# A negated rounding moves to GpSimd, and three weight splits move ahead in a fused attention and two-layer kernel

## The diff under test

Every negated rounding is done by GpSimd, at the head of its slot, ahead of the square; the square itself now waits only for g of two slots before. ScalarE and VectorE lose theirs. ScalarE's two wout1 splits go into the prologue, ahead of the four aw_hi copies, and wait there for the load of wout1; GpSimd's wout1 split goes to the end of its prologue. ScalarE's win2_hi goes from slot 6 to slot 0. GpSimd's win2_lo goes from slot 7, in one instruction, to slots 1 and 2, in two halves that wait for u of the same slot.

```diff
@@ tensor
-                    pe.wait_ge(*neg_made(tile, first, j, LAG_OUT1))
+                    pe.wait_ge(gneg_ready, at(1 - LAG_OUT1))
@@ scalar, prologue
+            act.wait_ge(wout1_landed, 16)
+            nc.scalar.activation(wout1_hi[:], wout1_odd, ACT.Copy).then_inc(wout1_hi_ready, 1)
+            act.wait_ge(wout1_hi_ready, 1)
+            nc.scalar.activation(wout1_neg_hi[:], wout1_hi[:].bitcast(F32), ACT.Copy, scale=-1.0).then_inc(wout1_neg_hi_ready, 1)
             for c in range(4):
                 act.wait_ge(aw_ready, c + 1)
@@ scalar, slot
-                if runs(first, LAG_NEG) and neg_by_scalar(first, j):
-                    act.wait_ge(g_ready, at(1 - LAG_NEG))
...
-                if first == W1_SPLIT_SLOT:
-                    act.wait_ge(wout1_landed, 16)
...
-                if first == 6:
+                if first == 0:
                     act.wait_ge(win2_landed, 16)
                     nc.scalar.activation(win2_hi[:], w_in2_sb[:], ACT.Copy).then_inc(win2_hi_ready, 1)
@@ vector, slot
-                if runs(first, LAG_NEG) and not neg_by_scalar(first, j):
...
-                    nc.vector.tensor_scalar(g_neg[:, gb, :], ubuf[:, (j - LAG_NEG) % U_BUFS, 1, :], -1.0, None,
-                                            ALU.mult).then_inc(gneg_ready[0], 1)
@@ gpsimd
             q_rest(1)
+            pool.wait_ge(wout1_hi_ready, 1)
+            nc.gpsimd.tensor_tensor(wout1_neg_lo[:], wout1_hi[:].bitcast(F32), wout1_odd, ALU.subtract).then_inc(wout1_neg_lo_ready, 1)
...
+                if runs(first, LAG_NEG):
+                    gb = (j - LAG_NEG) % G_BUFS
+                    if first >= LAG_NEG + G_BUFS:
+                        pool.wait_ge(out1_done, at(1 - LAG_NEG - G_BUFS))
+                    pool.wait_ge(g_ready, at(1 - LAG_NEG))
+                    pool.sem_inc(neg_begun, 1)
+                    nc.gpsimd.tensor_scalar(g_neg[:, gb, :], ubuf[:, (j - LAG_NEG) % U_BUFS, 1, :], -1.0, None,
+                                            ALU.mult).then_inc(gneg_ready, 1)
                 if runs(first, LAG_SQ):
                     r = rbuf[:, (j - LAG_SQ) % R_BUFS]
                     pool.wait_ge(relu_ready, at(1 - LAG_SQ))
                     if first <= SLOTS:
-                        if neg_by_scalar(first, j):
-                            pool.wait_ge(g_ready, at(-1))
-                        else:
-                            pool.wait_ge(*neg_made(tile, first, j, LAG_NEG))
+                        pool.wait_ge(g_ready, at(-1))
                     nc.gpsimd.tensor_tensor(r, r, r, ALU.mult).then_inc(sq_ready, 1)
+                if W2_SPLIT_SLOT <= first < W2_SPLIT_SLOT + 2:
+                    half = slice((first - W2_SPLIT_SLOT) * FF // 2, (first - W2_SPLIT_SLOT + 1) * FF // 2)
+                    pool.wait_ge(win2_hi_ready, 1)
+                    pool.wait_ge(u_ready, at(1))
+                    nc.gpsimd.tensor_tensor(win2_lo[:, half], w_in2_sb[:, half], win2_hi[:, half].bitcast(F32),
+                                            ALU.subtract).then_inc(win2_lo_ready, 1)
...
-                if first == W1_SPLIT_SLOT:
...
-                if first == 7:
-                    pool.wait_ge(win2_hi_ready, 1)
-                    nc.gpsimd.tensor_tensor(win2_lo[:], w_in2_sb[:], win2_hi[:].bitcast(F32), ALU.subtract).then_inc(win2_lo_ready, 1)
```

More of the change, by code:

```diff
@@ L75 @@
 COLSUM_SLOT = LAG_HID2 - 8
-NEG_ALONE = 12
 BODY = 2 * PAIRS
@@ L85 @@
 G_BUFS = 4
-W1_SPLIT_SLOT = 2
+W2_SPLIT_SLOT = 1
 WORK = (U_BUFS + Y_BUFS + Q_BUFS + R_BUFS) * 2 * TILE
@@ L218, in build @@
         ln_ready, inv_ready, g_ready, out1_done = sem("ln_ready"), sem("inv_ready"), sem("g_ready"), sem("out1_done")
-        gneg_ready, lo_begun = [sem("gneg_by_vector"), sem("gneg_by_scalar")], sem("lo_begun")
+        gneg_ready, lo_begun = sem("gneg_ready"), sem("lo_begun")
+        neg_begun = sem("neg_begun")
         g_copied = [sem(f"g_copied{i}") for i in range(G_BUFS)]
@@ L262, in ring_count @@
             return tile(lag, 0) * (16 * PAIRS // G_BUFS) + 16 * ((j - lag) % PAIRS // G_BUFS + 1)
[L264 to L275, removed]
         def runs(first, lag):
@@ L355, in slot @@
                     gb = (j - LAG_NEG) % G_BUFS
-                    sp.wait_ge(*neg_made(tile, first, j, LAG_NEG))
+                    sp.wait_ge(gneg_ready, at(1 - LAG_NEG))
                     sp.dma_start(g_lo[:, gb, :].bitcast(F32), ubuf[:, (j - LAG_NEG) % U_BUFS, 1, :]).then_inc(g_copied[gb], 16)
@@ L515, in slot @@
                     pe.wait_ge(win2_hi_ready, 1)
-                    pe.wait_ge(win2_lo_ready, 1)
+                    pe.wait_ge(win2_lo_ready, 2)
                     pe.wait_ge(qs_copied, Q_STEPS)
@@ L663, in slot @@
                     q_copy(first)
-                if first == W1_SPLIT_SLOT:
-                    act.wait_ge(wout1_landed, 16)
-                    nc.scalar.activation(wout1_hi[:], wout1_odd, ACT.Copy).then_inc(wout1_hi_ready, 1)
-                    act.wait_ge(wout1_hi_ready, 1)
-                    nc.scalar.activation(wout1_neg_hi[:], wout1_hi[:].bitcast(F32), ACT.Copy, scale=-1.0).then_inc(wout1_neg_hi_ready, 1)
-                if first == 6:
+                if first == 0:
                     act.wait_ge(win2_landed, 16)
@@ L886, in slot @@
                     q_rest(tile(0, 2))
-                if first == W1_SPLIT_SLOT:
-                    pool.wait_ge(wout1_hi_ready, 1)
-                    nc.gpsimd.tensor_tensor(wout1_neg_lo[:], wout1_hi[:].bitcast(F32), wout1_odd, ALU.subtract).then_inc(wout1_neg_lo_ready, 1)
-                if first == 7:
-                    pool.wait_ge(win2_hi_ready, 1)
-                    nc.gpsimd.tensor_tensor(win2_lo[:], w_in2_sb[:], win2_hi[:].bitcast(F32), ALU.subtract).then_inc(win2_lo_ready, 1)
                 if runs(first, LAG_OUT1) and last_of_tile(j, LAG_OUT1):
```

## The program it belongs to

```python
def _attn_ref(q, k, v, agents):              # q, k, v: 12480 x 128; agents: 49 x 128
    a2k = sm(agents, k)                      # softmax over 12480 keys
    agent_v = a2k @ v                        # 49 x 128
    q2a = sm(q, agents)                      # softmax over 49 agents
    return q2a @ agent_v
def _moe_ref(x, w_in, w_out, a, b):          # 128 -> 2048 -> 128
    h = x @ w_in
    P = a[0] + a[1]*h + a[2]*h*h + a[3]*h*h*h
    Q = 1.0 + abs(b[0])*abs(h) + abs(b[1])*h*h
    return (P / (Q + 1e-06)) @ w_out
def _moe2_ref(x, w_in, w_out, s, b):         # 128 -> 2048 -> 128
    r = maximum(x @ w_in, 0.0)
    return (s * (r*r) + b) @ w_out
```

## Where the time went without the edit

| | |
|---|---|
| measured, median of 3 runs | 1215.57 us (1214.53 to 1215.62) |
| the profiled execution | 1216.22 us, span 1214.1 us |
| TensorE matmul busy | 1183.7 us (97%) |
| ScalarE busy | 1086.4 us (89%) |
| VectorE busy | 1068.9 us (88%) |
| GpSimd busy | 647.8 us (53%) |
| chain that ended last | PE 89%, DVE 4%, ACT 3%, issue 2%, DMA 1% |

### Its profile

How to read it: one execution, slowest core, us unless ns; L and a number is a source line. 1 busy time by engine, 2 the same in 40 slices (tenths; PEclk the granted TensorE clock), 3 DMA queues, 4 the chain that set the end, 5 groups by cost and what they waited for, 6 DMA issues and landing times.

```text
span 1214.1 us, 15864 instructions
## 1 busy us (share of the span) xinstructions
PE 1183.7 (97%) x4609; PEld 806.2 (66%) x4609; DVE 1068.9 (88%) x1131; ACT 1086.4 (89%) x1337; POOL 647.8 (53%) x508
## 2 busy tenths in 40 slices
PE   8877899999999999999999999999999999999998
PEld 3666666666666666666666666666666666666665
DVE  2698999999999999999999999999999999999940
ACT  4497999999999999999999999999999999999963
POOL 0022465566556556655655565565566556556565
PEclk9888999999999999999999999999999999999999
DMA  8954434334433433343343343334333433433430
GB/s 303 346 149 118 98 94 105 96 100 98 98 99 96 105 97 98 97 97 100 95 105 97 98 97 97 98 96 105 96 98 97 97 97 97 105 97 98 98 82 16
DMA packets 68803, 132.41 MB, mean 109 GB/s; under 512 B 7784, under 2 KB 64936, under 8 KB 66856
## 3 DMA queue, kind: packets, MB, share of 16 engines
q0 software_dynamic: 29952, 51.13, 23.8%
q1 hardware_dynamic: 38824, 80.95, 17.9%
HBM read 23.42 MB, written 6.39 MB: 25 GB/s over the span
## 4 chain that ended last, share of the span: by engine, by line
PE 89%; DVE 4%; ACT 3%; issue 2%; DMA 1%; POOL 0%; SPq 0%; ACTq 0%; DVEq 0%; POOLq 0%
PE acc L552 27%; PE acc L494 13%; PE hid L524 7%; PE hid L525 7%; PE hid L526 7%; PE hid L478 7%; PE hid L479 7%; PE acc L499 4%; PE acc L497 3%; PE acc L496 3%; PE acc L412 1%; DVE work L832 1%; PE hid L388 1%; ACT work L631 1%; DVE work L814 1%
## 5 line engine op out<-in xcount | busy, mean ns | idle before, releaser
L876 POOL TENSOR_TENSOR work<-work 128x960 f32<-128x960 f32 x208 | 371.5, 1786 | 183.9 <-DVE work L832 91.6
L552 PE MATMUL acc<-work,wout_sb 128*128 128x480 f32 x832 | 368.3, 565 | 0.0
L881 POOL DMA_DIRECT2D g_lo<-g_neg x208 | 182.7, 879 | 328.0 <-DMA g_lo<-work 314.3
L802 DVE TENSOR_TENSOR work<-work,hid 128x960 f32<-128x960 f32 x208 | 239.0, 1149 | 40.4 <-ACT work L631 37.3
L832 DVE SCALAR_TENSOR_TENSOR work<-work,coef 128x960 f32<-128x960 f32 x208 | 257.4, 1237 | 16.2 <-ACT work L659 16.2
L814 DVE SCALAR_TENSOR_TENSOR work<-work,coef_den 128x960 f32<-128x960 f32 x208 | 263.3, 1266 | 0.0
L807 DVE SCALAR_TENSOR_TENSOR work<-work,coef,hid 128x960 f32<-128x960 f32 x208 | 252.5, 1214 | 6.5
L656 ACT ACTIVATE work<-hid 128x960 f32<-128x960 f32 x208 | 205.2, 987 | 43.1 <-PE hid L526 42.9
L478 PE MATMUL hid<-q_att,aw_hi 113*128 113x480 f32 x416 | 224.1, 539 | 6.6 <-DVE work L807 6.6
L552 PEld LDWEIGHTS acc<-work,wout_sb 128*128 128x128 f32 x832 | 157.0, 189 | 102.4 <-issue 89.0
L631 ACT ACTIVATE work<-hid,coef 128x960 f32<-128x960 f32 x208 | 224.9, 1081 | 0.0
(11 more groups left out here) (103 smaller groups left out, 1161.8 us busy)
## 6 DMA issues: line engine op xcount, KB each, us to landing
g_lo<-work SPq DMA_DIRECT2D x208, 240.0 KB, 2.2
g_lo<-g_neg POOLq DMA_DIRECT2D x208, 240.0 KB, 3.2
outT<-y_out SPq DMA_DIRECT2D x26, 240.0 KB, 2.0
work<-v SPq DMA_DIRECT2D x6, 1024.0 KB, 6.9
work<-qT SPq DMA_DIRECT2D x12, 480.0 KB, 3.8
work<-kT SPq DMA_DIRECT2D x5, 1024.0 KB, 5.3
w_in_sb<-w_in SPq DMA_DIRECT2D x2, 1024.0 KB, 12.8
wout_sb<-w_out SPq DMA_DIRECT2D x2, 1024.0 KB, 10.2
```

The costliest lines, as they stand in the source:

```text
L552: mm = nc.tensor.matmul(acc2[:, 0:TILE], wout2_sb[:, 2 * po + c, :], rbuf[:, (j - LAG_OUT2) % R_BUFS, c, :], start=(po == 0 and c == 0), s ...
L802: nc.vector.tensor_tensor(u, u, h, ALU.mult).then_inc(v_ready, 1)
L876: nc.gpsimd.tensor_tensor(r, r, r, ALU.mult).then_inc(sq_ready, 1)
```

## Measured

New time over old: 1.0815, so slower.

The changed kernel takes 1315.17 us (median of 4 runs, 1313.01 to 1317.24) against 1215.43 us for the kernel before in the same comparison: ratio 1.0815, 95% interval 1.0794 to 1.0835. It is 8.2% slower, where a gain of about 0.9% was forecast.

The account below looks back on a forecast made before the run. TensorE was taken to bound the even middle, VectorE and ScalarE the first 13 slots. Stalls of 10.0 us, minus 1, plus 2 for ScalarE's shed roundings gave about 11 us gain: forecast 1204.5 us, range 1200 to 1212.

Parts of the forecast that it names:

- TensorE limits the middle, the first slots can be shortened: Even middle, 300 to 1100 us: TensorE busy all 800.00 us; gains lie in the first 13 slots, paced by VectorE and ScalarE.
- the three stalls: First slots, VectorE: 2.51 us behind wout1 splits, 2.47 behind win2_hi, some 5.05 in L832 beside win2_lo; together 10.0 us.
- less 1 us: First slots: win2_hi, moved to slot 0, delays slot 1 by perhaps 1 us.
- the 2 us that it added for ScalarE's shed roundings: ScalarE sheds its rounding in 12 slots, worth perhaps 2 us where it was late.
- The rounding takes at most 0.9 us on GpSimd, less with one input: Middle, GpSimd: 480 columns take at most about 0.9 us, by the square's 1.79 us for 960; likely less.
- The pair ends 0 to 0.4 us behind the PSUM products, and VectorE has room: Middle: rounding plus square end 0 to 0.4 us late, L814 waits that long; VectorE has 0.3 us per slot, TensorE still limits.
- the product for g that took 6.29 us beside the split of win2 before: First slots: L832, with two SBUF inputs, takes 6.29 us instead of about 1.24 during GpSimd's 4.85 us win2_lo.
- the 0.3 us that the forecast counted as free: Middle: VectorE's free time per slot, besides 0.2 us gained from its own 0.41 us rounding in every second slot.
- The strongest way to be slower, 1245 us: Middle: rounding 1.2 us or more, L814 stands some 0.7 us, VectorE passes TensorE by 0.2 in 195 slots; chance slower 0.11.

## Looking back

### Why the forecast of a faster kernel was wrong

The main cause, shown by runs: with the rounding ahead of it, GpSimd's square runs on while VectorE starts the denominator's product, which reads two SBUF tensors and stands still until the square is done. That product went from 1.26 to 2.02 us on average, VectorE from 4.98 to 5.80 us per slot, past the 5.30 us that TensorE needs; the slot became 5.84 us long, and from the first to the last product of the second layer the kernel lost 103.6 us. With that product reading one input from PSUM (and its square left out) and all of GpSimd's work left in place, the kernel took 1251.98 us instead of 1315.17; with the copy to g_lo started earlier as well, 1202.73 us. The copy started earlier without the first edit gave only 1293.87 us.

1. **TensorE limits the middle, the first slots can be shortened: right.** The kernel with the weight splits moved and the roundings left in place took 1207.74 us, 8.7 us less than before. The forecast had 10.0 us for the three stalls less 1 us; the 2 us that it added for ScalarE's shed roundings were not measured by themselves. From the first matmul of the slots to the start of the second layer that kernel gained 7.8 us and the change itself only 3.3. In the change the denominator's product stood still in five slots before 130 us, 5.4 us in all, and with the splits alone in none. The first time was in slot 2, behind the second half of win2_lo, which came after a rounding (2.75 us instead of 1.21):

```profile
65.24 1.41 POOL L849 TENSOR_SCALAR g_neg<-work 128x480 fp32r<-128x480 f32 x1 [3.05 <-DVE work L805]
...
66.63 2.37 POOL L861 TENSOR_TENSOR win_lo<-w_in_sb,win_hi 128x1024 fp32r<-128x1024 f32 x1
...
67.26 2.75 DVE L787 SCALAR_TENSOR_TENSOR work<-work,coef_den 128x960 f32<-128x960 f32 x1
```

2. **The rounding takes at most 0.9 us on GpSimd, less with one input: the step that failed most.** It was scaled from the square's time per column, on the thought that one input can't cost more than two. It takes 1.40 us for 480 columns. In an idle GpSimd, multiplication by a constant cost 2.5 ns per column, a tensor times itself 1.67, whatever the output type. The Trainium skill, "GPSIMD Engine Reference", section "Engine selection", calls one-input elementwise work on GpSimd roughly line-rate and two-input work about 2 times slower than on VectorE. The order of the two forms is the other way round here: for 480 columns 1.41 us with a constant, 0.99 us for a tensor times itself, and 1.22 us for a difference of two tensors (x_lo, in the changed kernel). Shortened to 288 columns (0.94 us), the rounding left the kernel at 1221.97 us: this one term carries 93 us. That is not a loss beside the main cause, but the reason why the square ends so late that the product meets it.

3. **The pair ends 0 to 0.4 us behind the PSUM products, and VectorE has room: the mechanism right, the size wrong.** The forecast let the product with two SBUF inputs wait for the square by up to 0.4 us, inside VectorE's free time. Rounding and square take 3.16 us from a start 0.29 us behind the slot's first PSUM product, and the denominator's product starts 2.31 us behind that; the wait was 0.95 us in an ordinary slot. It also closes a loop, which the forecast did not draw: g, rounding, square, denominator and the next g took 5.52 us in one slot, above TensorE's 5.30. That a VectorE instruction with two SBUF inputs waits for GpSimd was read correctly from the product for g that took 6.29 us beside the split of win2 before. The Trainium skill, "GPSIMD Engine Reference", section "Specifications", names the same pair: VectorE instructions with two SBUF inputs, or in a 2-port mode. The trace agrees, and adds the size: a product that started 1.14 us before the square's end ended 1.02 us behind it, with 1.21 us of work of its own.

4. **Left out: VectorE's small instructions.** In the change they stand still behind the square as well. The cast of the softmax weights (0.25 us before) took 1.85 us, the addition of a constant to four columns (0.16 us) took 1.02 us, though neither reads two tensors. That is 0.31 us per slot, all of the 0.3 us that the forecast counted as free. The cast took 1.90 us in the kernel with the 0.94 us rounding too, which was still 0.5% slower than before; that the cast is the reason was not shown.

5. **Left out: GpSimd's own round.** GpSimd waited for the copy of g to g_lo before as well (184.8 us from 300 to 1100 us), but in time that it had free. Once it makes the rounding itself, the copy can't start before GpSimd's own rounding has ended, and rounding, copy and addition form one round. In the kernel whose denominator reads one input from PSUM this round took 5.17 us in a slot without work per tile, and the slots 5.48 us on average, above TensorE's 5.30; GpSimd was there either busy or waiting for the copy for all 800 us. It was hidden behind VectorE in the change (worth about 21 us there: 1293.87 us with the copy early), and showed as the limit once VectorE was freed (49 us: 1251.98 to 1202.73).

6. **The strongest way to be slower, 1245 us: named the right mechanism, and priced it too low.** It let the denominator's product alone stand still, by 0.7 us per slot; the product (0.76 us) and the small instructions (0.31) together made 5.80 us per slot of VectorE, where 0.2 us over TensorE had been allowed and 0.5 came. Its condition, a rounding of 1.2 us or more, held.

Whether shedding the roundings gains anything by itself stays open: the kernel freed of both costs took 0.9907 of before (0.9888 to 0.9927), the one with the splits alone 0.9934 (0.9914 to 0.9954), and the intervals overlap. A kernel with the square ahead of the rounding was not run either.

### What to carry to other kernels

Before GpSimd gets work beside VectorE, lay out the slot on a line: when GpSimd starts, how long its instructions take in that very form, and which VectorE instruction begins before they end. An instruction whose form has no row in the trace is the term to bound from above by something slower, not from a neighbour that seems harder; here an error of 0.5 us on an engine that was 53% busy cost 93 us. When a step changes engines, draw the loops anew as well: with the rounding on another engine GpSimd's wait for the copy fell into its free time, and with the rounding on GpSimd the same wait closed a round longer than the slot.

### What the runs showed of the hardware, unexpected

- GpSimd's product by a constant is slower than its product of a tensor with itself: 1.41 against 0.99 us for 480 columns, 2.61 against 1.79 us for 960, with fp32r and f32 output alike.
- VectorE instructions of a few columns stand still behind GpSimd's square as well: the addition of a constant to 4 columns took 1.02 us instead of 0.16, the cast of 196 columns 1.85 instead of 0.25. The reduction of the same 196 columns kept its time: 0.34 us beside the rounding in the changed kernel, 0.35 us beside the square in the kernel before.
- Which of the two waits goes by which began first. Where the denominator's product had begun before the square, it kept its 1.21 us and the square grew: from 1.78 to 2.17 us in 16 slots of the changed kernel's middle, and to about 2.65 us in most tiles of the kernel with the shorter rounding. In one of these the product ran from 332.81 us and the square from 333.01.
